# Routing hand-over of attention into two MoE layers: last logits added from PSUM, weights transposed earlier, first gates behind the ids, GpSimd's waits reordered

**Profile.** One profiled execution on the slowest core, in us unless ns is written; L12 is line 12 of the kernel. 1 busy time (PEld: TensorE's weight loads), 2 busy tenths in 40 slices (PEclk: granted clock), 3 DMA queues, 4 the chain that ended last, 5 costly groups with the idle time before them and its releaser, 6 DMA issues.

```text
span 389.7 us, 7547 instructions
## 1 busy us (share of the span) xinstructions
PE 375.5 (96%) x2864; PEld 340.5 (87%) x2864; DVE 267.0 (68%) x517; ACT 171.4 (44%) x217; POOL 100.0 (26%) x82
## 2 busy tenths in 40 slices
PE   4999999989999999999999999999999999999994
PEld 3888888778999899889989989989989899898983
DVE  2877778573999899999886748664484636647340
ACT  2344543525245324533533556545444655446410
POOL 1010000140341334142505888603022130010202
PEclk9999999999999999999999999999999999999999
DMA  7999999279999999999902289977666476430100
GB/s 278 354 378 383 322 339 317 57 256 406 388 388 389 391 375 362 328 341 354 348 2 79 72 296 314 358 265 263 183 242 244 156 260 216 134 132 1 54 0 36
DMA packets 56675, 98.04 MB, mean 252 GB/s; under 512 B 8628, under 2 KB 20788, under 8 KB 56512
## 3 DMA queue, kind: packets, MB, share of 16 engines
q1 hardware_dynamic: 46480, 82.90, 60.0%
q0 software_dynamic: 5088, 11.05, 8.3%
q10 hardware_dynamic: 5072, 3.61, 3.2%
HBM read 89.58 MB, written 12.68 MB: 262 GB/s over the span
## 4 chain that ended last, share of the span: by engine, by line
PE 94%; DMA 2%; ACT 1%; issue 1%; DVE 0%; POOL 0%; SPq 0%; ACTq 0%; POOLq 0%; DVEq 0%
PE ps_h L1426 40%; PE ps_y L1461 31%; PE ps_s L1293 4%; PE ps_u L1305 3%; PE ps_r L1339 3%; PE ps_o L1326 3%; PE ps_y L1473 3%; PE ps_t L1395 3%; PE ps_o L1318 2%; DMA table<-in_consts 1%; DMA xg<-x_rows,slot_id 1%; PE ps_h L1281 1%; PE ps_e L1386 0%; ACT o_t L661 0%; POOL out L582 0%
## 5 line engine op out<-in xcount | busy, mean ns | idle before, releaser
L994 DVE TENSOR_TENSOR w_lo<-raw,w_hi 128x2048 fp32r<-128x2048 f32 x48 | 109.2, 2286 | 22.0 <-ACT w_hi L735 21.7
L735 ACT CAST w_hi<-raw 128x2048 fp32r<-128x2048 f32 x48 | 90.7, 1905 | 6.9 <-PE ps_y L1461 6.0
L1426 PE MATMUL ps_h<-x_f,raw 128*128 128x128 f32 x768 | 89.0, 276 | 0.8 <-ACT x_f L740 0.8
L1426 PEld LDWEIGHTS ps_h<-x_f,raw 128*128 128x128 f32 x768 | 88.0, 192 | 1.9 <-issue 1.0
L1005 DVE SCALAR_TENSOR_TENSOR h_lo<-ps_h,h_hi 128x512 fp32r<-128x512 f32 x48 | 33.0, 688 | 56.7 <-ACT h_hi L744 56.7
L1461 PE MATMUL ps_y<-w_hi,h_hi 128*128 128x512 f32 x176 | 71.4, 406 | 0.0
L744 ACT ACTIVATE h_hi<-ps_h 128x512 fp32r<-128x512 f32 x48 | 28.7, 598 | 95.1 <-PE ps_h L1426 95.1
L1461 PE MATMUL ps_y<-w_hi,h_lo 128*128 128x512 f32 x176 | 69.0, 392 | 0.0
L1461 PE MATMUL ps_y<-w_lo,h_hi 128*128 128x512 f32 x176 | 68.7, 390 | 0.0
L538 POOL DMA_INDIRECT xg<-x_rows,slot_id x22 | 33.0, 1498 | 133.8 <-issue 79.0
L1461 PEld LDWEIGHTS ps_y<-w_hi,h_lo 128*128 128x128 f32 x176 | 33.1, 188 | 7.2
(11 more groups left out here) (181 smaller groups left out, 411.6 us busy)
## 6 DMA issues: line engine op xcount, KB each, us to landing
raw<-in_moe_w SPq DMA_DIRECT2D x64, 1024.0 KB, 7.6
q_t<-in_q_cols SPq DMA_DIRECT2D x16, 192.0 KB, 6.0
k_t<-in_k_cols SPq DMA_DIRECT2D x16, 192.0 KB, 6.2
x_rows<-rows ACTq DMA_DIRECT2D x8, 384.0 KB, 6.1
k_in<-in_k_rows SPq DMA_DIRECT2D x15, 192.0 KB, 6.5
v_in<-in_v_rows SPq DMA_DIRECT2D x15, 192.0 KB, 6.5
w_wide<-w_next SPq DMA_DIRECT2D x1, 2048.0 KB, 14.7
table<-in_consts SPq DMA_DIRECT2D x3, 192.0 KB, 5.1
```

The costliest lines, as they stand in the source:

```text
L735: nc.scalar.copy(w_hi[c], raw[:, 4 * job.par + c, :]).then_inc(hi_done[c], 1)
L994: nc.vector.tensor_tensor(w_lo[c], raw[:, 4 * job.par + c, :], w_hi[c].bitcast(F32), ALU.subtract).then_inc(lo_done[c], 1)
L1426: last = pe.matmul(dst, wt[:, kk * QF + fb * P:kk * QF + (fb + 1) * P], xt[:, kk, :], start=(kk == 0 and z == 0), stop=(kk == KD - 1 and z ...
```

**Old kernel.**

| what | value |
|---|---|
| median of three runs | 391.01 us |
| profiled execution: its own time, its span | 391.54 us, 389.7 us |
| TensorE (PE) busy | 375.5 us, 96% |
| weight loads (PEld) busy | 340.5 us, 87% |
| VectorE (DVE) busy | 267.0 us, 68% |
| ScalarE (ACT) busy | 171.4 us, 44% |
| GpSimd (POOL) busy | 100.0 us, 26% |
| mean HBM traffic | 262 GB/s |
| granted TensorE clock | 0.998 |

**Reference program.**

```python
def reference(q, k, v, moe..., moe2...):
    # 1. linear attention with decay: B=2, H=8, S=768, D=64
    for t in range(S):
        state = gamma * state + outer(k[t], v[t])
        y[t] = scale * q[t] @ state
    x = y.transpose(0, 2, 1, 3).reshape(1536, 512)
    # 2. MoE 1: 8 experts, F = 1024, top 1; tokens with x @ w_skip <= 0 stay as they are
    e = argmax(x @ w_gate); g = max softmax prob (sum + 1e-9)
    x[do] += g * relu(x[do] @ w1[e]) @ w2[e]
    # 3. MoE 2: the same without a skip, capacity per expert; tokens beyond it give 0
    e = argmax(x @ w_gate2)
    out = g * relu(x @ w1[e]) @ w2[e]
```

**Modification.** The last half batch's logits are summed in two steps: VectorE sums three copied parts, then adds the fourth from PSUM, which ScalarE no longer copies (it waits for that add before it copies the rows). The transposes of the second layer's routing weights move from behind the last step to ahead of the last `turn_rows`, and TensorE waits for their copy behind `map_first` instead of ahead of the loop. The first gates are computed behind `find_ids` instead of ahead of it, from exponentials in a tile of their own (`ex1`). GpSimd waits for the stored rows ahead of the ids, for the late ids behind other waits, and at the end for most stores ahead of the last scatters.

```diff
@@ gpsimd
-                hold(pool, ids_ready[0], r + 1)
                 for i in range(4):
                     pool.wait_ge(rows_stored[i], 16 + 16 * B)
+                hold(pool, ids_ready[0], r + 1)
                 for job in jobs[0:4]:
                     gather_first(job)
...
-                hold(pool, ids_ready[1], r + 1)
                 for a in range(2):
                     hold(pool, yo_free[a], r * 176 + 64)
+                hold(pool, turned, late[0].n)
+                hold(pool, ids_ready[1], r + 1)
                 for job in late[0:3]:
-                    hold(pool, turned, late[0].n)
                     gather_late(job)
...
                 nc.gpsimd.drain()
+                for a in range(2):
+                    hold(pool, next_free[a], r * 64 + 64)
+                hold(pool, idle_stored, r * 32 + 32)
+                hold(pool, dropped_stored, r * 192 + 192)
+                hold(pool, yo_free[0], r * 176 + 176)
                 hold(pool, block_scaled, r + 1)
                 scatter_late(last, 0)
                 hold(pool, y_taken, last.n + 2)
                 scatter_late(last, 1)
-                for a in range(2):
-                    hold(pool, yo_free[a], r * 176 + 176)
-                    hold(pool, next_free[a], r * 64 + 64)
-                hold(pool, idle_stored, r * 32 + 32)
-                hold(pool, dropped_stored, r * 192 + 192)
+                hold(pool, yo_free[1], r * 176 + 176)
@@ scalar
-                nc.scalar.copy(lg_parts[:, k % 2, hp], both[:, :, P:]).then_inc(parts_copied, 1)
+                if n == STEPS - 1:
+                    act.wait_ge(logits_copied, 2 * B)
+                else:
+                    nc.scalar.copy(lg_parts[:, k % 2, hp], both[:, :, P:]).then_inc(parts_copied, 1)
...
-                nc.scalar.activation(ex[:, g0:g1], below[:, g0:g1], ACT.Exp).then_inc(exp_done[0], 1)
+                nc.scalar.activation(ex1[:, g0:g1], below[:, g0:g1], ACT.Exp).then_inc(exp_done[0], 1)
@@ vector
+            def sum_first_parts(k):
+                dve.wait_ge(parts_copied, HP * k + HP - 1)
+                route.step(nc.vector.tensor_reduce(logits[:, k * HC:(k + 1) * HC, 0:NL],
+                                                   lg_parts[:, k % 2, 0:HP - 1].rearrange("p h c n -> p c n h"), AX_X, ALU.add))
+            def add_last_part(k):
+                both = ps_r[:, 0:HC * (P + NL)].rearrange("p (c w) -> p c w", c=HC)
+                dve.wait_ge(rows_done, STEPS)
+                nc.vector.tensor_tensor(logits[:, k * HC:(k + 1) * HC, 0:NL], logits[:, k * HC:(k + 1) * HC, 0:NL], both[:, :, P:],
+                                        ALU.add).then_inc(logits_copied, 1)
...
-            sum_logits(2 * B - 1)
+            sum_first_parts(2 * B - 1)
+            add_last_part(2 * B - 1)
             dve.wait_ge(logits_copied, 2 * B)
             choose(EARLY, G, route)
...
             place(slots0, P, rank, range(EARLY, G), slots_ready[0])
-            gates(gate, 0, G, route, exp_done[0], 2)
...
                 find_ids(1, slot_id0, ids_ready[0], chain)
+                gates(gate, ex1, chain, exp_done[0], 2)
                 gate_parts(gate, chain)
@@ tensor
+            def turn_w():
+                for hp in range(HP):
+                    last = pe.transpose(ps_t[0:E, hp * P:(hp + 1) * P], iw[:, hp, P + 1 + E:], ident)
+                last.then_inc(w_turn, 1)
...
+                if s == STEPS + 1:
+                    turn_w()
                 if s >= 2:
                     turn_rows(s - 2)
...
             keep_clock(ps_h[:, 0, :], 5)
-            for hp in range(HP):
-                last = pe.transpose(ps_t[0:E, hp * P:(hp + 1) * P], iw[:, hp, P + 1 + E:], ident)
-            last.then_inc(w_turn, 1)
             count_before(EARLY, G)
             keep_clock(ps_h[:, 0, :], 2)
...
             pe.wait_ge(carried_ready[0], 1)
-            pe.wait_ge(w_copied, 1)
             with pe.Fori(0, win.reg) as r:
                 map_first()
+                pe.wait_ge(w_copied, 1)
                 turn(jobs[0])
```

More of the change, by code:

```diff
@@ L98 @@
 LATE = 2
-BODY_STEPS = 86
+BODY_STEPS = 89
 def program(nc, q_cols, k_cols, k_rows, v_rows, w_route, moe_w1, moe_w2, moe2_w1, moe2_w2, capacity, consts, out):
@@ L138, in program @@
         ex = sb("ex", [P, G, E])
+        ex1 = sb("ex1", [P, G, E])
         hot = sb("hot", [P, G, E])
@@ L902, in choose_all, with gates @@
                 chain.step(nc.vector.tensor_reduce(tmp2[:], hot[:], AX_X, ALU.min))
-            def gates(dst, g0, g1, chain, done, value):
-                gs = slice(g0, g1)
+            def gates(dst, exps, chain, done, value):
                 dve.wait_ge(done, value)
-                chain.step(nc.vector.tensor_reduce(total[:, gs], ex[:, gs], AX_X, ALU.add))
-                chain.step(nc.vector.tensor_scalar(total[:, gs], total[:, gs], 1e-9, None, ALU.add))
-                chain.step(nc.vector.reciprocal(dst[:, gs], total[:, gs]))
+                chain.step(nc.vector.tensor_reduce(total[:], exps[:], AX_X, ALU.add))
+                chain.step(nc.vector.tensor_scalar(total[:], total[:], 1e-9, None, ALU.add))
+                chain.step(nc.vector.reciprocal(dst[:], total[:]))
             def ranks(g0, g1, chain, done):
@@ L1105, in idle_gates @@
             def idle_gates(chain):
-                gates(gate2, 0, G, chain, idle_exp, r + 1)
+                gates(gate2, ex, chain, idle_exp, r + 1)
                 gate_parts(gate2, chain)
@@ L1151, in late_gates @@
             def late_gates(chain):
-                gates(gate2, 0, G, chain, exp_done[1], r + 1)
+                gates(gate2, ex, chain, exp_done[1], r + 1)
                 gate_parts(gate2, chain)
```

**Outcome.** Change in run time: -0.41%.

The changed kernel took 389.43 us (median of 22 runs, 388.30 to 390.46), the kernel before 390.84 us (median of 22 runs, 389.94 to 391.93). The ratio is 0.9959, 95% interval 0.9951 to 0.9968: 0.41% faster, which is 1.60 us by the ratio (1.25 to 1.92 us by its interval) and 1.41 us by the medians. The forecast was 389.9 us.

The account below looks back on a forecast made before the run. TensorE, 96% busy in fixed order, passes on what the hand-over loses: 0.44 + 0.27 + 0.18 - 0.05 = 0.84 us, plus about 0.2 us at the end, together 1.05 of 391.01 us. Forecast 389.9 us, range 389.2 to 390.9.

Parts of the forecast that it names:

- The path: TensorE, 96% busy in fixed order: once the first expert's rows are in, all that follows starts earlier by the hand-over's loss.
- Logits from PSUM and early transposes: Before the rank count: one-hot tile at about 72.35 instead of 72.86 us, but only the transposes' 0.44 us is gained.
- The transposes' spill: Transposes moved into TensorE's wait for `o_t` may spill over by 0.05 us, subtracted from the gain.
- Gates behind the ids: Three gate steps fill 74.47 to 75.10 us ahead of the ids; moving them gives about 0.27 us.
- GpSimd's waits for stored rows: Waits between the ids and the first gather's issue, 75.80 to 75.98 us; moving them gives about 0.18 us.
- The next limit: Before the first expert: zeros run to about 79.6 us, gather lands near 79.8; TensorE's 1.10 us wait shrinks but stays.
- The end: Three or four waits of about 0.07 us each leave GpSimd's queue behind the last landing: about 0.2 us.
- The slower side: Row copy waits for the add, last rows stored later, or gates delay VectorE's first weight split and ReLU: 392.4 us.
- The chances: Whole kernel: faster by over 0.3% 0.44, within 0.3% 0.50, slower by over 0.3% 0.06.

**Why the prediction was right, and which terms were off.**

The main cause of the 1.41 us (0.41%, ratio 0.9959, interval 0.9951 to 0.9968) is the shorter hand-over from attention to the first expert: from the last turned rows on TensorE to the first gather on GpSimd it took 7.07 us before and 6.17 us after (7.08 us in the kernel before with only the end's waits moved, 6.18 to 6.19 us in three more kernels with the new hand-over), and the 18 jobs behind it passed the 0.90 us on whole, since from their first turn to the last scatter all eight profiled executions, these two and six of kernels with parts of the change put back or altered, have 305.4 us to within 0.1. The second cause is the end: from the last scatter to the end of the span it took 3.71 us before and 3.30 us after, and 3.29 to 3.31 us in four more kernels with the same end. Together 1.31 us.

- **The path.** Forecast: TensorE's fixed order passes on what the hand-over loses. Right: the jobs took 305.36 us before and 305.44 after.
- **Logits from PSUM and early transposes, 0.44 us.** Forecast: the addition makes the one-hot tile 0.5 us earlier, but TensorE is on zeros until 72.90 us, so the count gains only the transposes' 0.44 us. Right: from the last turned rows to the first rank step 3.72 us became 3.28. The two cuts are worth more together than each alone. With the transposes put back it was 3.73 us, with the copy and the four-part sum put back instead 3.49 us. So the addition is worth 0.21 us with early transposes and nothing without, and the transposes 0.44 us with it and 0.23 us without. The Trainium skill (PSUM — Partial Sum Buffer, section "Engine vs sequencer instructions") says that matmuls start and complete in program order; the trace with the transposes put back agrees, as the count's input was ready at 71.51 us and the count came behind the transposes, at 72.45 us.
- **The transposes' spill, 0.05 us.** Too careful: the last turned rows started 0.54 us behind the start of the `o_t` copy after and 0.53 us before. They fitted into the wait.
- **Gates behind the ids, 0.27 us.** Forecast: without the gate steps ahead of them the ids start at the end of their mapping. Right, and worth 0.30 us: from the end of the mapping (start of its group plus 0.46 us) to the ids' first step 0.33 us became 0.03.
- **GpSimd's waits for stored rows, 0.18 us.** Forecast: put ahead of the wait for the ids, they leave the way to the gather. Right: from the start of the ids' last step to the first gather 1.30 us became 1.13. This 0.17 us and the gates' 0.30 us are read from the trace; no run tells them apart, but with the transposes put back the two together left the gather 0.44 us nearer.
- **The next limit.** Forecast: the gather lands near 79.8 us, the matmuls on zeros ahead of the first expert end at 79.6, and TensorE still waits. This step missed: the zeros did end at 79.4 us by the profile, but the gather took 3.59 us instead of the 3.84 that the forecast had carried over, so in this trace the matmuls' wait was gone, and the weight load's was 0.29 us. It cost nothing that shows: with 0.86 us of the zeros left out (2.40 to 1.54 us) the turn came 3.60 us behind the gather's start.
- **The end, 0.2 us: the term that was mis-sized.** The forecast priced a wait at about 0.07 us and took three or four. Three left the place behind the last landing, and the stretch shrank by 0.41 us, 0.14 us each. In the chain before, two such waits in a row start at 385.79 and 385.95 us, 0.16 us apart: each is a register operation and a wait with its increment, and 0.07 us is only about half of that. Behind the last landing four increments lay 0.42 us from first to last: 0.16 us for a wait with register work, 0.10 us for one without. With six waits without register work added there, the end grew by 0.58 us, 0.10 us each.
- **The rest.** The two stretches give 1.31 us, inside the interval of 1.25 to 1.92 us; the forecast's 1.05 us is outside it. Its 389.9 us started from a median of 391.01 us for the kernel before, which came to 390.84 us in 22 runs: 0.17 of the 0.47 us between 389.9 and 389.43 is that. Whether the gather is also a little shorter after the change stays open: 3.84 and 3.71 us in two traces with the old hand-over, 3.52 to 3.62 and once 4.54 us in six with the new one. A gather shorter by 0.2 us would take the sum to about 1.5 us; no run shows it.
- **The slower side.** Forecast as possible: later stores, or VectorE behind TensorE at the first ReLU. The second came near: VectorE did its small steps until 85.55 us, and its part of the ReLU's output (`h_lo`) started 0.5 us behind the end of ScalarE's (`h_hi`); but TensorE's first output came 7.16 us behind the first hidden layer's start, 7.17 us before. Nothing was lost.
- **The chances.** "Within 0.3%" was put slightly above "faster" (0.50 to 0.44), and the measured 0.41%, with all of its interval, lies on the faster side. With the end at its measured price the forecast's sum would have been 0.84 + 0.41 = 1.25 us, 0.32%, on that side too.

**What to carry to other kernels.**

Before an operation is shortened, read which engine the next step waits for: here 0.5 us less on VectorE was worth nothing until 0.44 us of unrelated work left TensorE's queue in front of the count, and unrelated work belongs into a wait that exists anyway. Waits that have long been met still cost time when they stand behind the last landing or between a result and the transfer that needs it; put them ahead of the wait that ends last. When a gain is as small as the scatter of the runs, cut the traces at marks that repeat, and compare stretches, not spans.

**What was not expected of the hardware.**

A met wait on GpSimd's queue is cheap or dear by what comes with it: 0.04 us for a bare one (the four waits for stored rows, 0.17 us together), 0.10 us with its own increment, 0.16 us with register work ahead of it. The four bare ones show as only two instructions of their own in the kernel before:

```profile
L594 POOLq EVENT_SEMAPHORE  x2: 17/30/43, 75.8 to 75.9; - x2
```

The Trainium skill (Perfetto Trace Analysis, section "Identifying Dependency Chains") says that an instruction that waits on several engines may get EventSemaphore instructions with the further conditions ahead of it; the trace agrees with its two, of 17 and 43 ns. The waits with an increment take 17 ns each, and the gaps around them make up most of the 0.10 to 0.16 us.

The first gather of 128 rows took 3.5 to 3.8 us from its start to the turn in seven traces and 4.54 us in one. The end of attention moved by 1.2 us between the eight profiled executions (68.52 to 69.74 us), more than the hand-over's gain.
